# Sparse attention feeding two expert layers on one core: queries' rest on GpSimd, normalising per head pair, output weights split one period later

### Which function is being tuned?

```python
scores = scale * np.matmul(q, k.transpose(0, 1, 3, 2))        # 4 batches, 8 heads, 576 x 576, D = 64
kth = np.partition(scores, -32, axis=-1)[..., -32:-31]
scores = np.where(scores >= kth, scores, -1e9)
attn = softmax(scores)                                        # over keys, with 1e-9 in the sum
x = matmul(attn, v), heads side by side                       # 2304 x 512
# first expert layer: rows with x @ w_skip > 0 go to one of 8 experts
y = gate_w * (np.maximum(x @ w1[e], 0) @ w2[e])               # w1 512 x 1024, w2 1024 x 512
x = x + y                                                     # for those rows
# second layer, dense
out = (silu(x @ w_gate) * (x @ w_val)) @ w_out                # 512 x 1536, 1536 x 512
```

### Which lines change?

- At the start, SyncE loads the first keys and queries ahead of the constants; VectorE rounds and subtracts the first head's keys itself; TensorE makes the first four score tiles before it waits for the constants; GpSimd clears the DRAM scratch in window 2 and no longer before the first mask.
- For heads from 1 on, the rest of the queries is subtracted by GpSimd in place (128x640), and ScalarE copies it, rounded, into the upper half of the tile. VectorE did it for 64 partitions before.
- The normalisation is done per pair of heads: three pairs in windows 30 to 32 of the same period, the last behind its end. Before, it was done for all heads behind the end.
- The table of late expert tiles is made one window later, apart from the slots.
- The 12 pieces of the gate and value weights are split every third window of period 0 (before: every second). The 6 pieces of the output weights are loaded to their own buffers and split in every second window from 6 on of period 1 (before: in windows 24 to 35 of period 0).
- The last chunk's down projection alternates between two PSUM banks.

```diff
@@ -55,6 +55,7 @@
 PAIRS = NE // 2
+WO_AT = range(W_EXP, W_EXP + FC, 2)
 
@@ -153,6 +154,8 @@
         a32 = sb("a32", [P, FC, TOK])
+        with ExitStack() as r:
+            wor = [sb(f"wor{i}", [P, 2, DM], F32, r) for i in range(2)]
         ah = [sb(f"ah{i}", [P, HFC, P], F32R) for i in range(2)]
@@ -204,6 +207,7 @@
         k_hi = sem("k_hi")
+        q_left = sem("q_left")
         q_lo = sem("q_lo")
@@ -294,9 +298,6 @@
         def _(sp):
-            sp.dma_start(cs[:, :], cst).then_inc(const_in, 16)
-            sp.dma_start(w9s[:, :, :], w9).then_inc(const_in, 16)
-            sp.dma_start(tri2[:, :], tri).then_inc(const_in, 16)
 
@@ -320,8 +321,7 @@
                     f = 2 * (s - FC)
-                    sp.dma_start(wr[par][:, :, :, :].rearrange("p a b c -> p (a b c)").rearrange("p (f d) -> p f d", d=DM),
-                                 wo.rearrange("(c p) d -> p c d", p=P)[:, f:f + 2, :]).then_inc(raw_in[par], 32)
+                    sp.dma_start(wor[par][:, :, :], wo.rearrange("(c p) d -> p c d", p=P)[:, f:f + 2, :]).then_inc(raw_in[par], 32)
 
@@ -388,9 +388,11 @@
                     if m == 0:
-                        sp.wait_ge(split_lo, PREP)
+                        sp.wait_ge(split_lo, FC)
                         for par in range(2):
                             sp.wait_ge(split_out[par], FC // 2 * 32)
+                        raw(FC)
+                        raw(FC + 1)
                     for k in range(RING):
@@ -401,6 +403,8 @@
                     store(m - 1, down_part(w) // 2)
+                if m == 0 and w - 1 in WO_AT[:-2]:
+                    raw(FC + WO_AT.index(w - 1) + 2)
                 if W_EXP <= w < W_LATE:
@@ -418,6 +422,9 @@
             head(0)
+            sp.dma_start(cs[:, :], cst).then_inc(const_in, 16)
+            sp.dma_start(w9s[:, :, :], w9).then_inc(const_in, 16)
+            sp.dma_start(tri2[:, :], tri).then_inc(const_in, 16)
             head(1)
@@ -435,11 +442,10 @@
                     if c == 0:
-                        s = w // 2
-                        if w % 2 and s < FC:
-                            split_store(s)
-                        if w % 2 and s + 2 < PREP:
-                            raw(s + 2)
+                        if w % 3 == 1:
+                            split_store(w // 3)
+                            if w // 3 + 2 < FC:
+                                raw(w // 3 + 2)
                     else:
@@ -454,18 +460,23 @@
 
-            for g in range(2):
-                k_rest(g)
-
-            zeros = a32[:, :, :].rearrange("p f t -> p (f t)")[:, 0:SLOTS // P * DM].rearrange("p (r d) -> p r d", d=DM)
+            def q_rest(g):
+                pool.wait_ge(q_hi, g + 1)
+                nc.gpsimd.tensor_tensor(rq[:, :], rq[:, :], qs[g % 2][:, :], ALU.subtract).then_inc(q_left, 1)
+
+            def zero_scratch():
+                zeros = a32[:, :, :].rearrange("p f t -> p (f t)")[:, 0:SLOTS // P * DM].rearrange("p (r d) -> p r d", d=DM)
+                nc.gpsimd.memset(zeros, 0.0).then_inc(zero_ok, 1)
+                pool.wait_ge(zero_ok, 1)
+                pool.dma_start(xs.rearrange("(p r) d -> p r d", p=P), zeros).then_inc(scratch_zeroed, 16)
+                pool.dma_start(ys[0:SLOTS, :].rearrange("(p r) d -> p r d", p=P), zeros).then_inc(scratch_zeroed, 16)
+                pool.dma_start(ys[SLOTS:SLOTS + 1, :], zeros[0:1, 0, :]).then_inc(scratch_zeroed, 16)
+
             for i in range(2):
...
             nc.gpsimd.memset(xu[:, NT - 1, :, :], 0.0).then_inc(pads_zeroed, 1)
-            nc.gpsimd.memset(zeros, 0.0).then_inc(zero_ok, 1)
-            pool.wait_ge(zero_ok, 1)
-            pool.dma_start(xs.rearrange("(p r) d -> p r d", p=P), zeros).then_inc(scratch_zeroed, 16)
-            pool.dma_start(ys[0:SLOTS, :].rearrange("(p r) d -> p r d", p=P), zeros).then_inc(scratch_zeroed, 16)
-            pool.dma_start(ys[SLOTS:SLOTS + 1, :], zeros[0:1, 0, :]).then_inc(scratch_zeroed, 16)
+            q_rest(1)
+            k_rest(1)
 
@@ -483,8 +494,7 @@
                     f = 2 * (s - FC)
-                    raw = wr[par][:, :, :, :].rearrange("p a b c -> p (a b c)").rearrange("p (f d) -> p f d", d=DM)
-                    nc.gpsimd.tensor_tensor(wol[:, f:f + 2, :], raw, woh[:, f:f + 2, :], ALU.subtract).then_inc(split_lo, 1)
+                    nc.gpsimd.tensor_tensor(wol[:, f:f + 2, :], wor[par][:, :, :], woh[:, f:f + 2, :], ALU.subtract).then_inc(split_lo, 1)
 
@@ -512,6 +522,8 @@
                 m = c - 1
+                if m == 0 and w - 1 in WO_AT:
+                    split_rest(FC + WO_AT.index(w - 1))
                 if w == W_PLACE:
@@ -530,10 +542,13 @@
                         if g < HEADS and n % VT and step == 2:
+                            q_rest(g)
                             k_rest(g)
+                        if n == 2:
+                            zero_scratch()
                     if c == 0:
-                        if w % 2:
-                            split_rest(w // 2)
+                        if w % 3 == 1:
+                            split_rest(w // 3)
                     else:
@@ -560,8 +575,8 @@
                 h, p = n % WIN // VT * 2, n % VT
-                if n % WIN == 0:
-                    wait(act, xn_ready, n // WIN * NT)
+                if p == 0:
+                    wait(act, xn_ready, n // VT - HP + 1)
                 act.wait_ge(out_ready, n + 1)
@@ -573,6 +588,10 @@
                 nc.scalar.activation(qs[g % 2][:, :], rq[:, :], ACT.Copy).then_inc(q_hi, 1)
+
+            def q_upper(g):
+                act.wait_ge(q_left, g)
+                nc.scalar.activation(qs[g % 2][D:P, :], rq[D:P, :], ACT.Copy).then_inc(q_lo, 1)
 
@@ -587,8 +606,7 @@
                     f = 2 * (s - FC)
-                    nc.scalar.activation(woh[:, f:f + 2, :], wr[par][:, :, :, :].rearrange("p a b c -> p (a b c)").rearrange("p (f d) -> p f d", d=DM),
-                                         ACT.Copy).then_inc(split_hi, 1)
+                    nc.scalar.activation(woh[:, f:f + 2, :], wor[par][:, :, :], ACT.Copy).then_inc(split_hi, 1)
 
@@ -657,17 +675,22 @@
 
-            def keep_out(m, t):
+            def keep_out(m, t, banks=1):
                 n = NT * m + t
...
                 wait(act, out_st, n * 16)
-                nc.scalar.activation(osb[0:rows(t), :], pD[0:rows(t), :], ACT.Copy).then_inc(o_copied, 1)
+                nc.scalar.activation(osb[0:rows(t), :], (pD, pB)[t % banks][0:rows(t), :], ACT.Copy).then_inc(o_copied, 1)
 
...
                 if w == W_ROUTE:
+                    if m == 0:
+                        for par in range(2):
+                            act.wait_ge(split_out[par], FC // 2 * 32)
                     for t in range(NT):
                         router_tile(m, t)
+                if m == 0 and w in WO_AT:
+                    split_round(FC + WO_AT.index(w))
                 if w == W_PLACE:
@@ -695,18 +718,22 @@
 
-            for g in range(2):
-                q_round(g)
-                k_round(g)
+            q_round(0)
             copy_scores(0)
...
             exponent(0)
+            q_round(1)
+            k_round(1)
             copy_scores(2)
...
             exponent(1)
+            q_upper(1)
             for c in range(CH + 1):
...
                     n = c * WIN + w
+                    g = n // VT * 2 + 2 + (n % VT > MID)
+                    if g < HEADS and n % VT and (n - 1) % VT % MID == 3:
+                        q_upper(g)
                     if 0 < n <= N:
@@ -715,13 +742,12 @@
                         exponent(n + 2)
-                    g = n // VT * 2 + 2 + (n % VT > MID)
                     if g < HEADS and n % VT and (n - 1) % VT % MID == 1:
...
                     if c == 0:
-                        if w % 2 == 0:
-                            split_round(w // 2)
+                        if w % 3 == 0:
+                            split_round(w // 3)
                     else:
@@ -730,16 +756,11 @@
                 if k % 2:
-                    keep_out(CH - 1, k // 2)
+                    keep_out(CH - 1, k // 2, 2)
 
...
         def _(dve):
-            dve.wait_ge(const_in, 48)
-            nc.vector.tensor_copy(upb[:, :], tri2[:, 0:P]).then_inc(const_ok, 1)
-            nc.vector.tensor_copy(oneb[:, :], tri2[:, P:2 * P]).then_inc(const_ok, 1)
-
-
             def largest(n, r):
@@ -790,14 +811,14 @@
 
-            def normalise(m):
-
-                dve.wait_ge(out_copied, (m + 1) * WIN)
-                link(nc.vector.tensor_scalar(rden[:, :, :], xu[:, :, :, D], 1e-9, None, ALU.add))
-                link(nc.vector.reciprocal(rden[:, :, :], rden[:, :, :]))
-                for t in range(NT):
-                    nc.vector.tensor_tensor(xn[:, t, :].rearrange("p (h d) -> p h d", h=H), xu[:, t, :, 0:D],
-                                            rden[:, t, :].unsqueeze(2).to_broadcast([P, H, D]), ALU.mult).then_inc(xn_ready, 1)
+            def normalise(m, hp):
+
```

(55 more changed lines are left out.)

### What does the profiler show before the change?

One profiled execution on the slowest core, in us unless ns is written; L12 is line 12 of the kernel. 1 busy time (PEld: TensorE's weight loads), 2 busy tenths in 40 slices (PEclk: granted clock), 3 DMA queues, 4 the chain that ended last, 5 costly groups with the idle time before them and its releaser, 6 DMA issues.

```text
span 1392.9 us, 32346 instructions
## 1 busy us (share of the span) xinstructions
PE 1191.5 (86%) x13132; PEld 1013.7 (73%) x13132; DVE 903.3 (65%) x1854; ACT 533.8 (38%) x1086; POOL 668.1 (48%) x429
## 2 busy tenths in 40 slices
PE   3666668699789988999799988999899987789987
PEld 2554556577579977787589976777799866669975
DVE  5999999888786688778366688878865310022210
ACT  3556564354443334444243335445422211111111
POOL 5889895755553347554443347655732130020022
PEclk9677665799899979999899979999999889999999
DMA  6565325499434352999244352996334439934410
GB/s 231 169 199 177 135 81 179 138 370 365 166 134 157 122 179 77 366 338 326 93 154 147 122 179 96 357 349 212 127 122 144 177 114 382 386 128 147 153 38 27
DMA packets 127198, 263.41 MB, mean 189 GB/s; under 512 B 8823, under 2 KB 25591, under 8 KB 126784
## 3 DMA queue, kind: packets, MB, share of 16 engines
q1 hardware_dynamic: 118240, 245.35, 49.8%
q0 software_dynamic: 3520, 11.52, 2.5%
q10 hardware_dynamic: 5280, 4.33, 1.0%
HBM read 233.27 MB, written 31.07 MB: 190 GB/s over the span
## 4 chain that ended last, share of the span: by engine, by line
PE 64%; issue 15%; DVE 9%; POOL 5%; DMA 4%; ACT 3%; ACTq 0%; SPq 0%; DVEq 0%; POOLq 0%
PE pC L1048 8%; PE pA L1036 8%; PE psTU L957 4%; PE psTU L973 4%; DVE wk L760 4%; PE pD L1115 4%; PE pD L1116 3%; PE pD L1117 3%; PE psS L948 3%; DVE m L751 2%; DMA e<-in_w 2%; PE pA L1099 2%; PE pB L1099 2%; PE pA L1101 2%; PE pB L1101 2%
## 5 line engine op out<-in xcount | busy, mean ns | idle before, releaser
L475 POOL TENSOR_SCALAR sc<-sc,m 128x576 f32<-128x576 f32 x144 | 260.4, 1808 | 302.9 <-DVE m L751 187.8
L751 DVE MAX8 m<-wk 128x8 f32<-128x576 f32 x432 | 310.3, 746 | 0.1
L760 DVE MATCH_REPLACE8 wk<-m,wk 128x576 f32<-128x576 f32 x288 | 213.9, 743 | 0.0
L477 POOL TENSOR_TENSOR ex<-sc,ex 128x576 f32<-128x576 f32 x144 | 206.1, 1431 | 12.0
L957 PE MATMUL psTU<-cs,ex 128*128 128x128 f32 x720 | 126.9, 313 | 75.8 <-POOL ex L477 65.6
L559 ACT ACTIVATE pT<-psTU 128x640 f32<-128x640 f32 x144 | 101.5, 705 | 215.0 <-PE psTU L957 212.9
L510 POOL TENSOR_TENSOR al<-a,ah 128x768 fp32r<-128x768 f32 (+1 forms) x40 | 67.8, 1696 | 225.5 <-ACT ah L658 225.3
L957 PEld LDWEIGHTS psTU<-cs,ex 128*128 128x128 f32 x720 | 93.4, 158 | 105.0 <-POOL ex L477 80.5
L548 ACT ACTIVATE sc<-psS 128x576 f32<-128x576 f32 x144 | 93.8, 651 | 158.5 <-POOL ex L477 106.5
L1036 PE MATMUL pA<-xTe,e 128*64 128x64 f32 x4224 | 137.4, 224 | 12.6 <-issue 8.5
L1036 PEld LDWEIGHTS pA<-xTe,e 128*64 128x64 f32 x4224 | 129.5, 138 | 24.5 <-issue 20.5
(11 more groups left out here) (137 smaller groups left out, 2409.0 us busy)
## 6 DMA issues: line engine op xcount, KB each, us to landing
e<-in_w SPq DMA_DIRECT2D x132, 1024.0 KB, 7.9
wh<-wh_scratch SPq DMA_DIRECT2D x48, 512.0 KB, 3.5
wl<-wl_scratch SPq DMA_DIRECT2D x48, 512.0 KB, 4.5
rq<-in_qx SPq DMA_DIRECT2D x32, 320.0 KB, 4.9
rk<-in_kx SPq DMA_DIRECT2D x32, 288.0 KB, 4.6
wh_scratch<-wh SPq DMA_DIRECT2D x12, 512.0 KB, 2.7
wl_scratch<-wl SPq DMA_DIRECT2D x12, 512.0 KB, 4.2
vb<-in_vx SPq DMA_DIRECT2D x16, 325.0 KB, 4.1
```

The lines of the kernel that those rows point to most:

```text
L475: nc.gpsimd.tensor_scalar(sc[n % SB][:, :], sc[n % SB][:, :], m8[n % SB][:, TOPK - 1:TOPK], None, ALU.is_ge).then_inc(mask_ready, 1)
L477: nc.gpsimd.tensor_tensor(ex[n % 2][:, 0:S], sc[n % SB][:, :], ex[n % 2][:, 0:S], ALU.mult).then_inc(probs_ready, 1)
L751: nc.vector.max(m8[n % SB][:, 8 * r:8 * r + 8], (wk[n % 2] if r else sc[n % SB])[:, :]).then_inc(done, 1)
L760: nc.vector.match_replace(out=wk[n % 2][:, :], in_to_replace=m8[n % SB][:, 8 * r:8 * r + 8], in_values=(wk[n % 2] if r else sc[n % SB])[:, ...
```

### How long did it take before?

| | |
|---|---|
| median of 3 runs | 1396.59 us (1395.56 to 1398.27) |
| the profiled execution's own time | 1394.79 us |
| its span | 1392.9 us |
| PE busy | 1191.5 us, 86% |
| DVE busy | 903.3 us, 65% |
| POOL busy | 668.1 us, 48% |
| ACT busy | 533.8 us, 38% |
| 45 to 278 us (most of period 0, routing of period 1) | PE 155.58, DVE 225.95, ACT 125.53, POOL 188.00 of 233 us; 154 GB/s |
| 300 to 360 us (experts, period 1) | PE 58.72, DVE 46.61, POOL 32.34 of 60 us; DMA share 1.00, 359 GB/s |
| 1330 to 1393 us (last down projection) | PE 50.77, POOL 16.61 of 63 us |

### Did it help?

New time over old: 0.9841, so faster.

| | before | after |
|---|---|---|
| median | 1396.07 us (4 runs, 1393.89 to 1398.27) | 1373.49 us (4 runs, 1371.73 to 1376.82) |
| ratio | | 0.9841, 95% interval 0.9816 to 0.9866 |
| span of the profiled execution | 1392.9 us | 1372.3 us |
| DVE / POOL / ACT busy | 903.3 / 668.1 / 533.8 us | 882.3 / 701.5 / 559.3 us |
| mean granted clock of TensorE | 0.904 | 0.909 |

The kernel became 22.6 us faster; 27 us had been forecast, within a range that holds the result. The sum came out near, its terms did not. The two traces, cut at the same landmarks, show it. A "turn" goes from GpSimd's multiplication by the mask for the last window of a period to the slots of the routing behind it; a "middle" is from there to the next turn. "Period 0 behind it" ends where the first turn starts.

A forecast was written before the change was run, and what follows sets the result against it. VectorE, 97% busy, was taken to bound period 0; later periods TensorE in expert and dense stages, chains between. Terms -7.5 - 10 - 8 - 4 - 5 + 5 = -29.5 us gave 1367 us, shaded to 1369, range 1356 to 1384.

The forecast's parts named there:

- The start: Start of period 0: with the first head alone in front, the first MAX8 moves from 16.58 us to near 9 us, 7.5 us less.
- the four turns: Turns after period 0: normalising moved ahead was to save 8 us, later query rests near the routing windows 4 us more.
- the tail: Last chunk's down projection: the second bank removes TensorE's 5.4 us wait for the bank's copy-out, 5 us less.
- the output weights: Period 1: 3.1 MB of output weights move in, two thirds into stages with full DMA engines at 359 GB/s, plus 5 us.
- the normalisation by pairs of heads: Period ends: three quarters move ahead, worth little in period 0, 2.5 us in each of four later turns, counted as 8 us.
- the queries' rest: VectorE's subtraction moved to GpSimd: 10 us less of 14 us of gaps in period 0, 4 us less near later routing windows.
- eight gaps of 14 us: Period 0's chain: gaps of 1.3 to 2.2 us, 14 us in all, expected to go when the queries' rest leaves VectorE.
- The 1.2 us of waiting a head: VectorE: waiting counted beside the queries' rest of 1574 ns a head, expected to go with it.
- the way to the other side: Period 0: GpSimd becomes the limit with late masks; period 1's experts starve behind output weights; 1402 us; chance of slower 0.03.

### Why the prediction held as a sum and missed in its terms

The kernel went from 1396.07 to 1373.49 us, ratio 0.9841 (0.9816 to 0.9866). 1369 us had been forecast, with 1356 to 1384 as the range. Below, a turn is the stretch from GpSimd's last mask of a period to the slots of the routing behind it, a middle is the stretch from there to the next turn, and the tail is the last chunk's down projection. That the sum came so near is luck in part. The start and period 0 had been put at 17.5 us less together and gave 1.1; the four turns at 12 and gave 15.4; the tail at 5 and gave 6.4; the output weights at 5 us more, and the middles of periods 1 to 3 grew by 2.3.

**The main cause of the gain is the normalisation by pairs of heads**, with the start second and the tail third. With all heads normalised at the end of the period again the changed kernel took 1387.63 us instead of 1373.49, so this part is worth 14.1 us. Before, 4.3 to 5.9 us of multiplications stood on VectorE between the last head and the routing at every turn; after, 0.83 us. It paid in the turns into periods 2, 3 and 4, 16.6 us together (4.6, 6.2 and 5.8 us; single turns of equal kernels differ by up to 3 us). The turn into period 1 kept its length, and no run shows why. The forecast named the mechanism and gave it 8 us: 2.5 us in each of four turns, which is 10, written down as 8 without a reason. The gain per later turn is about the whole of the multiplications taken away, not half. And a part of it is TensorE's clock. In the turn into period 4 TensorE had waited 1.72 and 1.25 us for normalised rows, and the routing behind it had a granted clock of 0.51, the level of 1.2 GHz. In the changed kernel one wait of 1.64 us was left, the routing had 0.98, the level of 2.4 GHz, and the same 101 matmuls took 5.95 us of TensorE instead of 9.95. Over the three later turns the mean clock rose from 0.77, 0.81 and 0.80 to 0.88, 0.91 and 0.94, and it was 0.81 in each with all heads normalised at the end again. The Trainium skill, "TensorE: Matmul & The Clock Gate", section "Part 1: The HAM clock gate", says that the array's clock is set by how busy TensorE has lately been; the kernel with the longer waits had the lower clock, as by that rule.

**The start was right.** 7.5 us less was forecast; the first MAX8 came at 8.3 us instead of 16.6. With the new start alone the kernel before took 1390.08 us, 6.4 us less (ratio 0.9957, 0.9940 to 0.9973): of the 8.3 us, 6.2 were left at the end of period 0. The clearing of the scratch, which then stood among GpSimd's masks, may have taken the rest.

**The step that failed is the queries' rest**, forecast as 10 us less in period 0 and 4 us less in later turns. The forecast read eight gaps of 14 us in the chain besides the subtractions of 1.57 us each. They are the same thing: in the "gap" at 44.34 us VectorE ran the subtraction, 2.23 us long, and from the first MAX8 of period 0 to the last it was idle for only 0.9 of 187.6 us. The 1.2 us of waiting a head lie outside this stretch. The subtractions, 12.9 us in that stretch, did leave VectorE, and its busy time there fell from 186.75 to 180.58 us, as 6.6 us of normalising came in. Yet period 0 became 7.2 us longer behind the first MAX8 (192.9 to 200.1 us), for GpSimd was now the engine that ended it. With the rest back on VectorE and all else changed the kernel took 1357.70 us. So moving it cost 15.8 us instead of saving 14: 1.7 us in period 0 (equal kernels differ by 2.3 us there), 10.1 us at the turns, and the remainder in the last stretches, where the clock differed and the rest has no part.

The forecast compared amounts of work, 4.7 us of GpSimd in a window against 4.8 us of VectorE, and took 4 of 14 us off for it. It named late masks of an overloaded GpSimd only as the way to the other side, with 0.03 for a slower kernel. It did not look at what the moved instruction waits for. GpSimd works through its list in order, and the new subtraction waits for ScalarE to round the queries; ScalarE does that late in its own window, behind work that waits for GpSimd's mask of that very window. The same holds for the split of a weight piece one window after its rounding. In period 0 that made 8.5 + 7.1 us of waits in GpSimd's stream, late masks, late free score buffers, and 10.5 us in which VectorE waited for scores once it had begun. It is shown by the order alone: with the keys' rest ahead of the queries' the kernel took 1359.84 us, and with the weights' splits one window later as well 1350.59 us, 22.9 us below the kernel after with not one instruction more or less. Of period 0 the first took 3.2 us and the second 9.1, so there the weights' waits, which the forecast did not have either, weighed more than those of the queries. VectorE and GpSimd then were busy for 50.00 and 49.16 of 50 us in the middle of period 0, instead of 45.89 and 41.63. The work does fit; the waits did not.

The three pairs of normalising in period 0 took 1.78, 1.85 and 1.08 us of multiplications on VectorE. They did not lengthen it: with all heads normalised at the end again period 0 took 199.9 us, against 200.1.

**At the turns the rests cost too**: with them back on VectorE the four turns took 134.8 us, not 144.9. About half is a shared resource. While GpSimd subtracted a rest, two small operations of VectorE with two inputs took 1.00 and 1.11 us, against 0.23 us each before; the reduction between them kept its 0.22 us. From the copied ranks to the slots that made 4.9 us against 3.2, in each of the three turns that have a next chunk; with the rests on VectorE all four took 3.2 us. The Trainium skill, "SBUF — State Buffer", section "Who interferes with whom", says that a VectorE instruction with two inputs in SBUF contends with a GpSimd instruction that reads SBUF, and that the ports they share are an exclusive lock. The measured times agree: both stretched operations end within 0.1 us behind the end of a subtraction of GpSimd, and the reduction has one input. The other half of the 10.1 us is not traced to a cause.

**The tail was right in size.** 5 us less was forecast from the waits for the bank's copy; the tail went from 55.4 to 49.0 us, and with the last chunk's down projection in one PSUM bank again it took 54.5. The kernel's time as a whole moved by only 2.3 us then, which is inside its interval.

**What the output weights cost is not settled.** 5 us more was forecast for 3.1 MB in a period whose expert stage has full DMA engines. The middles of periods 1 to 3 grew by 2.3 us together, but they took 758.5 us where the output weights were still split in period 0 (the kernel before with the new start alone), 5.8 us more than before with the same work in them. A cost below that can't be seen in these traces. A DMA share of 1.00 in the experts' stretch said that the DMA engines were full, not that TensorE waited for them; it was busy for 58.72 of 60 us.

What stays open: the parts do not add up one by one. With the rests on VectorE the kernel was 38.8 us faster than before, of which normalising, start and tail explain about 26. The move of the output weights' splits out of period 0, their spacing in threes and the later table were not run alone; they and the clock of the last stretches are the candidates for the rest.

### What carries over to other kernels?

Before work moves to an engine with room, find in its queue what the moved instruction will wait for and what stands behind it. If its producer itself waits for this queue's next results, put ready work ahead of the instruction, or the instruction one or two steps behind its producer; here that was worth as much (22.9 us) as the whole change (22.6 us). Before a "gap" of the chain is counted as time to gain, look in the engine's timeline for what it ran then. Normalise, round or reduce in the slack of the period the parts that are ready, so that only the last part stands at a turn, and count what an engine's wait there does to TensorE's clock behind it.

### What did the runs show that was not expected?

- A reordering without any change of work took 22.9 us of 1373.5 us.
- The queries' rest took 0.82 us on VectorE at the start of the kernel before and 1.31 to 2.24 us in the rest of period 0, each time for 64x640; on GpSimd, over 128x640, it took 1.55 us.
- The multiplication for a pair of heads (128x640) takes 0.83 us on VectorE at the turns and 1.9 us in most other places; a small operation of 128x64 takes 0.23 or 1.0 us. A mean over all of them would have hidden both levels.
- Kernels that do the same in period 4 differ by 4 us there (207.7 to 211.8 us) with the granted clock at 0.98 or 0.95, and kernels that do the same in period 0 by 2.3 us; single effects of 2 or 3 us can't be read from one trace of this kernel.
